# A three-layer kernel on one core: the second and third token tiles of the first feed-forward layer's input product are computed as seven block products for each pair of chunks

## The edit

Tile 0 is computed as before. For tiles 1 and 2 the program takes the transposed input product of two chunks (256 features) and both tiles (1024 tokens), with the 512 input rows cut in two halves, as a 2 x 2 block product: seven block products of 6 matmuls each (`e_product`) stand for eight. There are 8 such units. Around them:

- during tile 0, VectorE and ScalarE also make four sums of blocks of x (`xt_*`) with their high and low parts, and the splitting of the second layer's output weights moves in part from GpSimd to ScalarE;
- each unit has four sums of weight blocks (`w_sums`), split with three further blocks (`w_high`, `w_low`), four bank snapshots by ScalarE (`e_copy`), four sums by VectorE (`e_sum`), and relu and square of the four results from SBUF (`e_square`);
- results of tile 1 are split and projected one unit later; squares of tile 2 are kept in the place of the used input weights, and are projected in a last run of 16 `project` calls, after all units;
- output weights for tiles 1 and 2 come again from DRAM through a ring of four;
- the second layer's weights are split during that last run, and its first seven products are issued three chunks before its end (before: two).

```diff
 STEP_OF = {T1: 1, T3: 2, T2: 3, T4: 4}
+UNITS = FC1 // 2
+RING = 4
...
-    H_BANK, Y_BANK = 0, 4
+    H_BANK = 0
+    Y_BANK = [4, 4, 0]
+    LT_BANK, O_BANK = 0, 2
+    E_BANK = [[0, 1, 2, 0, 1, 0, 2], [3, 1, 2, 3, 1, 3, 2]]
...
+    E_HOME = [0, 2, 1, 3]
 
     def prev_at(i):
...
@@ -338,6 +402,16 @@
     QK_LOADS = 2
     V_LOADS = 2 + 2 * LATE
     WARM_UPS = 6
+
+    def wait_projected(eng, n):
+
+        if n < 0:
+            return
+        if n % FC1 == FC1 - 1:
+            eng.wait_ge(y_done, DC * (n // FC1 + 1))
+        else:
+            eng.wait_ge(projected, (FC1 - 1) * (n // FC1) + n % FC1 + 1)
+
     LAST = PAIRS - 1
     MACROS = NG * PAIRS
...
+                else:
+                    sp.wait_ge(w1_out_ready, FC1 + n - RING + 1)
+                sp.dma_start(ring[:, n % RING, :], w1_out[:, n % FC1, :]).then_inc(ring_in[n % RING], 16)
+
+            def load_w2_in(s):
+
                 for f in range(HALF2):
                     sp.dma_start(w2_in_raw[:, 2 * s + f, :, :],
-                                 w2_in[:, 2 * s:2 * s + 2, 512 * f:512 * (f + 1)]).then_inc(w2_in_sem, 16)
-            sp.dma_start(w2_out_raw[:, :, :], w2_out).then_inc(w2_out_sem, 16)
...
+                    load_w2_in(0)
+                if n == FC1 + 2:
+                    sp.wait_ge(e_prod, NPROD * (UNITS - 1) + 4)
+                    load_w2_in(1)
+                load_ring(n)
 
             def store(k):
                 for u in range(2):
...
+            def w_high(q, part):
+
+                hi = w_hi[q % 2]
+                if part == 0:
+                    if q == 0:
+                        act.wait_ge(w1_out_ready, 11)
+                    wait(act, e_prod, NPROD * (q - 1))
+                    dst, src = hi[:, A11:A12 + 1, :, :].rearrange("p a c f -> p (a c) f"), w1_in_raw[:, 2 * q, :, :]
+                elif part == 1:
+                    dst, src = hi[:, A22, :, :], w1_in_raw[:, 2 * q + 1, 2:4, :]
+                else:
+                    act.wait_ge(w_summed, 4 * (q + 1))
+                    dst, src = hi[:, S1:S4 + 1, :, :].rearrange("p (b a) c f -> p b (a c f)", b=2), w_sums_all
+                nc.scalar.activation(dst, src, ACT.Copy).then_inc(w_hi_done, 1)
...
+            def w_out_high(n):
+
+                if n != 2 * FC1:
+                    wait_projected(act, n - (3 if n > 2 * FC1 else 2))
+                act.wait_ge(ring_in[n % RING], 16 * ((n - FC1) // RING + 1))
+                nc.scalar.activation(w1_out_hi_at[out_slot(n)], ring[:, n % RING, :], ACT.Copy).then_inc(w1_out_hi_done, 1)
+
+            def e_copy(q, n):
+
+                prod = SNAP_OF[n]
+                act.wait_ge(e_prod, NPROD * q + prod + 1)
+                nc.scalar.activation(e_snap(n), ps[:, E_BANK[q % 2][prod], :], ACT.Copy).then_inc(e_snap_done, 1)
+
+            def e_square(q, n):
+
+                act.wait_ge(e_sum_done, SUMS * q + n + 1)
+                part = e_snap(E_HOME[n])
+                nc.scalar.activation(part, part, ACT.Relu).then_inc(e_relu_done, 1)
+                act.wait_ge(e_relu_done, SUMS * q + n + 1)
+                chunk_of, tile = n_chunk(q, n)
+                if tile == 1:
+                    m = FC1 + chunk_of
+                    act.wait_ge(act_lo_done, m - 1)
+                    wait_projected(act, m - 2)
+                    nc.scalar.activation(act_sq[:, m % 2, :], part, ACT.Square).then_inc(sq_done, 1)
+                else:
+                    nc.scalar.activation(w1_in_raw[:, chunk_of, :, :].rearrange("p c f -> p (c f)"), part, ACT.Square).then_inc(kept, 1)
+
+            def n_chunk(q, n):
+
+                return [(2 * q, 1), (2 * q, 2), (2 * q + 1, 2), (2 * q + 1, 1)][n]
+
...
+                    w_high(0, 1)
+                if j == 14:
+                    w_high(0, 2)
+
+            for q in range(UNITS):
+                if q > 0:
+                    e_square(q - 1, 2)
+                    e_square(q - 1, 3)
+                    w_out_high(FC1 + 2 * q - 1)
+                e_copy(q, 0)
+                e_copy(q, 1)
+                if q == 0:
+                    y_out(0)
+                if q + 1 < UNITS:
+                    for part in range(3):
+                        w_high(q + 1, part)
+                else:
+                    for part in range(3):
+                        y_high(0, part)
+                e_square(q, 0)
+                w_out_high(FC1 + 2 * q)
+                e_copy(q, 2)
+                e_square(q, 1)
+                e_copy(q, 3)
+            e_square(UNITS - 1, 2)
+            e_square(UNITS - 1, 3)
+            w_out_high(2 * FC1 - 1)
 
             def w2_in_high(n, b):
 
+                if b == B11:
+                    act.wait_ge(w2_in_sem[0], 16)
+                elif b == B21:
...
+            def second(j):
+
+                n = 2 * FC1 + j
+                if j == 0:
+                    act.wait_ge(e_prod, NPROD * UNITS)
+                    act.wait_ge(act_lo_done, 2 * FC1)
+                else:
+                    wait_projected(act, n - 3)
+                act.wait_ge(kept, j + 1)
+                nc.scalar.activation(act_hi_at[out_slot(n)], w1_in_raw[:, j, :, :].rearrange("p c f -> p (c f)"), ACT.Copy).then_inc(second_hi_done, 1)
+                w_out_high(n)
+
+            for j in range(FC1):
+                second(j)
+                if j == 8:
+                    y_out(1)
+                if 10 <= j < 13:
+                    y_high(1, j - 10)
+                if 1 <= j < 1 + NPROD:
+                    w2_in_high(j - 1, SPLIT_ORDER[j - 1])
 
 
...
+            def w_sums(q):
+
+                a11, a12, a21, a22 = (w1_in_raw[:, 2 * q + n // 2, 2 * (n % 2):2 * (n % 2) + 2, :] for n in range(4))
+                wait(dve, w_ready, 3 * q)
+                dve.tensor_tensor(w_sum_at(0), a21, a22, ALU.add).then_inc(w_summed, 1)
+                dve.tensor_tensor(w_sum_at(2), a11, a21, ALU.subtract).then_inc(w_summed, 1)
+                dve.wait_ge(w_summed, 4 * q + 1)
+                dve.tensor_tensor(w_sum_at(1), w_sum_at(0), a11, ALU.subtract).then_inc(w_summed, 1)
+                dve.wait_ge(w_summed, 4 * q + 3)
+                dve.tensor_tensor(w_sum_at(3), a12, w_sum_at(1), ALU.subtract).then_inc(w_summed, 1)
+
+            def w_low(q, part):
+
+                hi, lo = w_hi[q % 2], w_lo[q % 2]
+                dve.wait_ge(w_hi_done, 3 * q + part + 1)
+                if part == 0:
+                    dst, top = (t[:, A11:A12 + 1, :, :].rearrange("p a c f -> p (a c) f") for t in (lo, hi))
+                    src = w1_in_raw[:, 2 * q, :, :]
+                elif part == 1:
+                    dst, top = (t[:, A22, :, :] for t in (lo, hi))
+                    src = w1_in_raw[:, 2 * q + 1, 2:4, :]
+                else:
+                    dst, top = (t[:, S1:S4 + 1, :, :].rearrange("p (b a) c f -> p b (a c f)", b=2) for t in (lo, hi))
+                    src = w_sums_all
+                dve.tensor_tensor(dst, src, top, ALU.subtract).then_inc(w_ready, 1)
...
+            def split(n):
+
+                u = n % 2
+                dve.wait_ge(sq_done, n + 1)
+                dve.tensor_copy(act_hi[:, u, :], act_sq[:, u, :]).then_inc(act_hi_done, 1)
+                dve.wait_ge(act_hi_done, n + 1)
+                dve.tensor_tensor(act_lo[:, u, :], act_sq[:, u, :], act_hi[:, u, :], ALU.subtract).then_inc(act_lo_done, 1)
+                w_out_low(n)
+
+            def e_sum(q, n):
+
+                prod, part, _, _ = SUM_OF[n]
+                if n == 2:
+                    dve.wait_ge(e_snap_done, SNAPS * (q + 1))
+                    first = e_snap(3)
+                else:
+                    dve.wait_ge(e_prod, NPROD * q + prod + 1)
+                    dve.wait_ge(e_snap_done, SNAPS * q + part + 1)
+                    first = ps[:, E_BANK[q % 2][prod], :]
+                dve.tensor_tensor(e_snap(E_HOME[n]), first, e_snap(part), ALU.add).then_inc(e_sum_done, 1)
+
...
+                if j == 14:
+                    w_low(0, 0)
+                    w_low(0, 1)
+                if j == 15:
+                    w_low(0, 2)
+
+            for q in range(UNITS):
+                if q + 1 < UNITS:
+                    w_sums(q + 1)
+                if q > 0:
+                    split(FC1 + 2 * q - 1)
+                if q + 1 < UNITS:
+                    for part in range(3):
+                        w_low(q + 1, part)
+                else:
+                    for part in range(3):
+                        y_low(0, part)
+                if q == 0:
+                    y_out(0)
+                e_sum(q, 0)
+                split(FC1 + 2 * q)
+                for n in range(1, SUMS):
+                    e_sum(q, n)
+            split(2 * FC1 - 1)
 
             def w2_in_sum(b, left, right):
 
                 dve.tensor_tensor(w2_raw_of[b], left, right, ALU.subtract).then_inc(w2_in_step, 1)
 
-            def w2_in_low(n, b):
-
...
+            def second(j):
+
```

(196 more changed lines are left out.)

224 lines of the change are left out of this document (112 added, 112 removed).

## The computation

```python
x = attn_out.transpose(0, 2, 1, 3).reshape(1536, 512)   # banded attention, 2 x 8 heads, 768 tokens, 64 wide
# first feed-forward layer: w_in 512 x 2048, w_out 2048 x 512
h = np.maximum(x @ w_in, 0.0)
x = h * h @ w_out
# second feed-forward layer: w_in 512 x 1024, w_out 1024 x 512
h = x @ w_in
e = np.exp(h - h.max(-1, keepdims=True))
solu = h * (e / (e.sum(-1, keepdims=True) + 1e-09))
ln = (solu - mean(solu)) / np.sqrt(var(solu) + 1e-06) * g_ln
out = ln @ w_out
```

## Baseline

| | |
|---|---|
| time, median of 3 runs | 488.63 us (488.43 to 489.08) |
| the profiled execution | 487.6 us, span 485.8 us |
| TensorE matmul busy | 473.1 us (97%), 2706 matmuls |
| VectorE busy | 302.3 us (62%) |
| ScalarE busy | 258.3 us (53%) |
| GpSimd busy | 111.3 us (23%) |
| chain of work that ended last | PE 91%, DVE 3%, ACT 2% |
| of it: `hidden` (L1273), `project` (L1288) | 27%, 27% |
| granted TensorE clock | full in every slice |

### One profiled run, no edit

One profiled execution on the slowest core, in us unless ns is written; L12 is line 12 of the kernel. 1 busy time (PEld: TensorE's weight loads), 2 busy tenths in 40 slices (PEclk: granted clock), 3 DMA queues, 4 the chain that ended last, 5 costly groups with the idle time before them and its releaser, 6 DMA issues.

```text
span 485.8 us, 7630 instructions
## 1 busy us (share of the span) xinstructions
PE 473.1 (97%) x2706; PEld 381.1 (78%) x2706; DVE 302.3 (62%) x738; ACT 258.3 (53%) x564; POOL 111.3 (23%) x142
## 2 busy tenths in 40 slices
PE   7899998999999999999999999999999999999997
PEld 4666775788888888888888888888887888888875
DVE  6888885446753454334434666598488776858471
ACT  4899995434334443344335555555455556564441
POOL 4776775039940000000000000073202200000000
PEclk9999999999999999999999999999999999999999
DMA  6665775350000000000000000000000101010011
GB/s 202 215 220 204 240 260 177 131 220 0 0 0 0 1 0 1 0 0 0 0 1 0 0 0 1 0 0 1 1 0 1 44 1 43 1 43 23 22 45 43
DMA packets 12527, 26.03 MB, mean 54 GB/s; under 512 B 3408, under 2 KB 5712, under 8 KB 12368
## 3 DMA queue, kind: packets, MB, share of 16 engines
q1 hardware_dynamic: 12496, 25.64, 15.2%
HBM read 22.48 MB, written 3.15 MB: 53 GB/s over the span
## 4 chain that ended last, share of the span: by engine, by line
PE 91%; DVE 3%; ACT 2%; issue 1%; DMA 1%; POOL 0%; SPq 0%
PE ps L1273 27%; PE ps L1288 27%; PE ps L1338 14%; PE ps L1312 10%; PE ps L1156 4%; PE ps L1201 4%; PE ps L1165 2%; PE ps L1321 2%; PE ps L1211 1%; ACT probs L563 1%; DVE probs L822 1%; DMA k_sb<-in_k_t 1%; POOL probs L476 0%; DVE y_lo_even L970 0%; ACT pt_sb L572 0%
## 5 line engine op out<-in xcount | busy, mean ns | idle before, releaser
L619 ACT ACTIVATE ps<-ps 128x512 f32<-128x512 f32 x48 | 27.9, 582 | 134.2 <-PE ps L1273 134.2
L935 DVE CAST act_hi<-act_sq 128x512 fp32r<-128x512 f32 x48 | 22.3, 464 | 115.4 <-ACT act_sq L624 112.6
L1273 PE MATMUL ps<-x_hi,w_in_hi 128*128 128x512 f32 x192 | 75.2, 392 | 0.3 <-issue 0.3
L1273 PE MATMUL ps<-x_hi,w_in_lo 128*128 128x512 f32 x192 | 74.8, 389 | 0.0
L1273 PE MATMUL ps<-x_lo,w_in_hi 128*128 128x512 f32 x192 | 74.7, 389 | 0.0
L1288 PE MATMUL ps<-act_hi,w_out_hi 128*128 128x512 f32 x192 | 74.7, 389 | 0.0
L1288 PE MATMUL ps<-act_hi,w_out_lo 128*128 128x512 f32 x192 | 74.7, 389 | 0.0
L1288 PE MATMUL ps<-act_lo,w_out_hi 128*128 128x512 f32 x192 | 74.7, 389 | 0.0
L545 POOL TENSOR_TENSOR y_sums<-y_raw 128x256 f32<-128x256 f32 x6 | 5.2, 860 | 225.7 <-DVE w_out_lo L940 178.7
L476 POOL TENSOR_TENSOR probs<-probs,row_inv 128x512 f32<-128x512 f32 (+1 forms) x48 | 45.6, 972 | 21.8 <-DVE row_inv L835 21.8
L563 ACT ACTIVATE probs<-probs,neg_max 128x272 f32<-128x272 f32 (+2 forms) x96 | 46.7, 489 | 6.3 <-DVE neg_max L822 6.3
(11 more groups left out here) (134 smaller groups left out, 884.0 us busy)
## 6 DMA issues: line engine op xcount, KB each, us to landing
w_in_raw<-in_w_in SPq DMA_DIRECT2D x12, 512.0 KB, 3.8
w_out_raw<-in_w_out SPq DMA_DIRECT2D x8, 512.0 KB, 4.6
v_sb<-in_v SPq DMA_DIRECT2D x16, 192.0 KB, 3.0
out<-out_sb SPq DMA_DIRECT2D x12, 256.0 KB, 2.0
k_sb<-in_k_t SPq DMA_DIRECT2D x7, 408.0 KB, 6.6
q_sb<-in_q_t SPq DMA_DIRECT2D x7, 384.0 KB, 5.4
w_out_raw<-in_w_out SPq DMA_DIRECT2D x1, 2048.0 KB, 10.4
v_sinks<-in_v SPq DMA_DIRECT2D x64, 4.0 KB, 2.0
```

Source lines behind the costliest of these rows:

```text
L619: nc.scalar.activation(ps[:, H_BANK + u, :], ps[:, H_BANK + u, :], ACT.Relu).then_inc(relu_done, 1)
L935: dve.tensor_copy(act_hi[:, u, :], act_sq[:, u, :]).then_inc(act_hi_done, 1)
L1273: last = mm(ps[:, H_BANK + u, :], w[:, u, c, :], x[:, c, t * TILE1:(t + 1) * TILE1], start=(c == 0 and m == 0), stop=(c == DC - 1 and m == 2))
```

## On the chip

New time over old: 0.9923, so faster.

The changed kernel takes 483.74 us (median of 5 executions, 482.76 to 485.7) against 488.43 us (487.6 to 489.08) of the kernel before. The ratio on record is 0.9923, 95% interval 0.9904 to 0.9943; the two medians by themselves give 0.9904, at the edge of that interval. In a later run the same pair gave 484.13 against 487.42 us, 0.9926 (0.9902 to 0.9951).

The account below looks back on a forecast made before the run. The prediction took TensorE to bound the kernel where the change acts: 488.6 - 10.8 + 1.6 + 2.7 + 2.0 + 0.5 = 484.6 us. It forecast 484.5 us, range 481.5 to 488.5.

Parts of the forecast that it names:

- The saving, 10.8 us: Tiles 1 and 2: 48 of 384 input matmuls go, at 0.2257 us each, worth 10.8 us, all on the path.
- The units stay bound by TensorE: Seven full units: 14.9 us on TensorE against some 10 us DVE and 9 us ACT; tightest loop 10.5 us against 12.2.
- End of tile 0, 1.6 us: End of tile 0: last chunk and last weight split against one projection of 2.7 us leave TensorE 1.6 us idle.
- Unit 0, 2.7 us: Unit 0: third snapshot comes near 12.2 us, sixth product due at 9.5, with one projection to fill; costs 2.7 us.
- End of the last unit, 2.0 us: After the last unit: sum, squares and split need 4.7 us against one projection of 2.7 us; costs 2 us.
- The run of projections keeps up: Final run of projections: about 2.5 us of DVE work a chunk against 2.7 us, so it keeps up.
- small irregularities: Ripples, place not given: 0.5 us added to the sum.
- The strongest counter-case: ACT/DVE loop overruns 1 us in each of eight units, projections DVE-bound by 0.1 us a chunk: about 494 us; slower, 0.11.

## Review

### Why the prediction was right, point by point

The main cause: the seven-product form takes 48 of 384 input matmuls from TensorE, which bounds this stretch, and that is worth 10.9 us; some 7 us of it are given back at three seams, the places where TensorE waits for ScalarE and VectorE. With the 48 matmuls computed again, and all else as changed, the kernel took 494.72 us, 10.8 us over the changed kernel by the ratios and 1.45% over the kernel before. The forecast was 484.5 us in a range of 481.5 to 488.5, and 483.74 was measured. A unit below is the block product of two chunks for tiles 1 and 2: seven products of 6 matmuls, with up to two projections of 12 between them. A snapshot is ScalarE's copy of a finished product out of its bank.

- **The saving, 10.8 us.** Right: 48 matmuls at 0.2257 us were forecast, and the run with them put back gave 10.8 us. The pitch was read 0.4% low, since the count of 443 in 100 us takes in matmuls that overlap its edges; by starts it is 0.2267 us, which makes 10.9 us. TensorE was busy without a break from 188 to 290 us.
- **The units stay bound by TensorE.** Right, with a little more room than was said. Some 10 us of VectorE and 9 of ScalarE work were estimated for a unit of 14.9 us; busy were 9.8 and 9.9 us (66.51 and 67.23 in 102 us). The third snapshot of each unit, which frees the bank for the sixth product, was estimated near 10.5 us into it, against 12.2 where it is needed. In unit 4 it ended at 243.2 us, 10.1 us after the unit's start at 233.0, and the product that needs it began at 245.3. The timeline of ScalarE there (start, duration, instruction):

```profile
237.91 1.06 ACT L778 ACTIVATE w_ops_hi_odd<-w_sums_home 128x1024 fp32r<-128x1024 f32 x1
240.87 0.63 ACT L797 ACTIVATE e_snaps_home<-e_snaps_home 128x512 f32<-128x512 f32 x1 [1.89 <-DVE e_snaps_home L1225]
241.53 0.63 ACT L804 ACTIVATE act_sq<-e_snaps_home 128x512 f32<-128x512 f32 x1
242.07 0.62 ACT L785 ACTIVATE w_out_hi<-w_out_ring 128x512 fp32r<-128x512 f32 x1
242.59 0.58 ACT L791 ACTIVATE e_snaps_home<-ps 128x512 f32<-128x512 f32 x1
```

  ScalarE sits idle for 1.89 us between the weight split and the first square, since VectorE first takes the low parts and then the sum. The loop is long through its order, not through the engines' load.
- **End of tile 0, 1.6 us.** Right: 1.5 us idle, 1.8 by distances between starts. The wait is for the last weight split, which stands on VectorE behind the last chunk of tile 0. With it done one chunk earlier the wait was gone, and the kernel took 481.77 us, on average at full clock 1.9 us less than the changed kernel.
- **Unit 0, 2.7 us.** The forecast was that the sixth product is due 9.5 us into the unit and the third snapshot ends at 12.2. Right in size for the idle time (2.4 us, 2.6 from start to start; the snapshot ended 12.2 us in, at 183.65 after 171.46) and in cause: the snapshot that frees the bank stands on ScalarE behind a square, which waits for the first sum, which stands on VectorE behind the copies of tile 0's outputs and unit 1's weights. With that snapshot put first the wait went; 1.0 us of idle came up in unit 1, so only about 2.6 us of the 4.4 hoped for were gained (481.12 us), and 1.8 us on average at full clock. A trace gives what a wait costs; its removal gives less where the queues behind it are late as well. The Trainium skill, "TensorE: Matmul & The Clock Gate", section "Architectural detail: the array is 16× 32×32, not 1× 128×128", says that ScalarE and VectorE take instructions strictly in order. The runs agree: the snapshot started at 183.07 us, behind the square, and with the order changed at 180.17, while that square still waited for its sum.
- **End of the last unit, 2.0 us.** Right: 1.6 us idle, 1.9 by distances between starts. No run took it away; this number is read from the trace alone.
- **The run of projections keeps up.** Right: no wait from 297.4 us to its end, with VectorE 91% busy, the thinnest margin of the kernel.
- **What the sum lacked, and where it was lucky.** After the wait in unit 0, the granted clock was about half of full for some 3 us in the profiled execution, which cost 1.5 us. The forecast had 0.5 us for small irregularities and nothing for the clock. The seams without the clock came to 6.5 us of the 6.8 allowed. The low clock adds about 1.5 us where it occurs: the changed kernel averages 484.4 us over its eight executions at 0.996 or less, and 483.0 over its four at full clock. The other side of the balance is the starting point: 488.6 us, the first measurement of the kernel before, is 1.5 us above its average at full clock in the later runs (487.1). So it is partly luck that the time was met within 0.8 us. The difference is the better test: 4.1 us less were forecast, and 4.1 were measured at full clock (483.0 against 487.1), 4.7 by the first medians and 3.7 by the ratio on record.

The strongest counter-case, the loop of each unit overrunning by 1 us and a run of projections bound by VectorE (494 us), did not occur: there is no wait in units 1 to 7 before the last seam, and none in the run of projections.

### What to carry to other kernels

Price a saving of matmuls at the pitch of the engine's own starts, and then walk over the seams: the first unit, the last unit, and each place where the pipeline has less TensorE work to hide behind than in the steady state. In the steady state this change cost nothing; about 7 of 10.9 us went at three seams, and moving a few instructions in in-order queues brought 3.7 of them back (483.0 to 479.3 us on average at full clock). Before counting on a wait's removal, look where the other engines' queues stand at that moment: in this kernel the lateness taken out of unit 0 came up again 10 and 17 us later, at less than half its size.

### What the runs showed of the hardware that was not expected

- After idle time the first matmuls are slower even at full clock: the first takes 0.50 us in place of 0.39, and 24 matmuls behind a 2.4 us wait took 5.78 us in place of 5.44. Of these 0.34 us, 0.16 are reckoning and no slowness: in a full stretch a matmul's 0.39 us overlap the one before it by 0.16, and behind a gap there is none to overlap.
- The granted clock can fall in the middle of a busy kernel on one core. From the timeline of TensorE in the changed kernel, behind the wait that ends at 183.71 us:

```profile
184.04 0.55 PE L1630 MATMUL ps<-xt_hi,w_ops_lo_even 128*128 128x512 f32 x1
...
185.25 0.63 PE L1630 MATMUL ps<-xt_hi,w_ops_lo_even 128*128 128x512 f32 x1
185.68 0.63 PE L1630 MATMUL ps<-xt_lo,w_ops_hi_even 128*128 128x512 f32 x1
...
188.15 0.39 PE L1630 MATMUL ps<-x_hi,w_ops_hi_odd 128*128 128x512 f32 x1
```

  Starts are 0.43 us apart there, the lower level of 1.2 GHz, against 0.227 at 2.4 GHz. The Trainium skill, "TensorE: Matmul & The Clock Gate", section "Wait — 56ns, not 53.3ns?", gives 426.7 ns and 215.7 ns for this width. The first agrees; the second is 5% under the 227 ns of this float32r kernel, and the measurement decides. Why two profiles with the same wait kept the full clock and two did not stays open.
- The clock of an execution can move the time by as much as the smaller edits did: the changed kernel took 482.5 us at a mean clock of 0.999 and 486.5 us at 0.993. The mean does not settle the time, though: one execution at 0.995 took 482.37 us, the shortest of all twelve. With differences of half a per cent, executions are better compared at like clock, and several of them.
